# Thirteen small tensors moved behind the large ones in SBUF, and a pad before the mix buffers

## What was changed

Thirteen small tensors, 2,020 bytes of each partition in all, were declared between `w2_lo` and `h_hi`. They are now declared last, behind the attention's buffers, with `ident` and `ones` first among them. `x_sh` has 16,416 bytes of a partition, 128 x 128.25; a pad behind it rounds the address of `mixin` up to a multiple of 128. The sizes of all other large tensors are multiples of 128 bytes. No instruction is added, removed or reordered.

```diff
+LINE = 128
...
         w2_lo = sb(ctx, "w2_lo", [P, NF1, E], F32R)
 
-        params = sb(ctx, "params", [P, 5 * KT])
-        g_col, muk_col, mur_col, omk_col, omr_col = (params[:, i * KT:(i + 1) * KT] for i in range(5))
-        ident = sb(ctx, "ident", [P, P])
-        ones = sb(ctx, "ones", [P, P])
-        masks = sb(ctx, "masks", [P, 3, KB])
-        neg_half = sb(ctx, "neg_half", [P, NW_U])
-        var_e = sb(ctx, "var_e", [P, NW_U])
-        rstd = sb(ctx, "rstd", [P, NW_U])
-        top = sb(ctx, "top", [P, 2, H])
-        tot = sb(ctx, "tot", [P, 2, H])
-        top_d = sb(ctx, "top_d", [P, 4])
-        bias_d = sb(ctx, "bias_d", [P, 2, 4])
-        tot_d = sb(ctx, "tot_d", [P, 2, 4])
-
         h_hi = sb(ctx, "h_hi", [P, 2, N], F32R)
         h_lo = sb(ctx, "h_lo", [P, 2, N], F32R)
...
         x_sh = sb(L, "x_sh", [P, 2, KT, NMAX + 1])
+        sb(L, "before_mix", [P, (-nc.sbuf_base % LINE) // 4])
         mixin = sb(L, "mixin", [P, KT, NMAX])
         mix0_hi = sb(L, "mix0_hi", [P, KT, NMAX], F32R)
         mix0_lo = sb(L, "mix0_lo", [P, KT, NMAX], F32R)
...
         probT = sb(ctx, "probT", [P, 8 * GU])
+
+        ident = sb(ctx, "ident", [P, P])
+        ones = sb(ctx, "ones", [P, P])
+        params = sb(ctx, "params", [P, 5 * KT])
+        g_col, muk_col, mur_col, omk_col, omr_col = (params[:, i * KT:(i + 1) * KT] for i in range(5))
+        masks = sb(ctx, "masks", [P, 3, KB])
+        neg_half = sb(ctx, "neg_half", [P, NW_U])
+        var_e = sb(ctx, "var_e", [P, NW_U])
+        rstd = sb(ctx, "rstd", [P, NW_U])
+        top = sb(ctx, "top", [P, 2, H])
+        tot = sb(ctx, "tot", [P, 2, H])
+        top_d = sb(ctx, "top_d", [P, 4])
+        bias_d = sb(ctx, "bias_d", [P, 2, 4])
+        tot_d = sb(ctx, "tot_d", [P, 2, 4])
```

## The program it belongs to

```python
def attention(q, k, v):                     # 4 x 8 x 576 x 64
    # full attention over rows averaged by 4, repeated 4 times, plus
    # attention over keys at a distance under 4
    out_up = np.repeat(sm_attn(mean4(q), mean4(k), mean4(v)), 4, axis=2)
    scores = np.where(abs(pos[:, None] - pos[None, :]) < 4, scale * q @ k.T, -1e9)
    return out_up + softmax(scores) @ v

def layer1(x, g_ln, w_ch1, w_ch2):          # 512 -> 2048 -> 512
    xn = (x - mean(x)) / np.sqrt(var(x) + 1e-6) * g_ln
    return x + np.maximum(xn @ w_ch1, 0.0) @ w_ch2

def layer2(x, mu_k, mu_r, w_k, w_v, w_r):   # 512 -> 1024 -> 512
    xk = mu_k * x + (1 - mu_k) * x_prev     # x_prev: the token before
    xr = mu_r * x + (1 - mu_r) * x_prev
    k = np.maximum(xk @ w_k, 0.0)
    return sigmoid(xr @ w_r) * (k * k @ w_v)
```

## Baseline

| what | value |
| --- | --- |
| time, median of three runs | 793.51 us (793.47 to 795.19) |
| the profiled execution: its time, and its span | 796.8 us, 794.7 us |
| TensorE matmuls busy | 774.3 us (97%), 6,492 matmuls |
| weight loads busy | 704.4 us (89%) |
| VectorE, ScalarE, GpSimd busy | 54%, 35%, 29% |
| mean granted TensorE clock | 0.998 |
| L933 `h_hi` x `w_hi`, `h_lo` x `w_hi`, `h_hi` x `w_lo` | 313, 295, 294 ns, 512 of each |
| L916 `xc_hi` x `w_hi`, `xc_lo` x `w_hi`, `xc_hi` x `w_lo` | 305, 297, 296 ns, 512 of each |
| L986, three products | 401, 400, 399 ns, 144 of each |

### Its profile

One profiled execution on the slowest core, in us unless ns is written; L12 is line 12 of the kernel. 1 busy time (PEld: TensorE's weight loads), 2 busy tenths in 40 slices (PEclk: granted clock), 3 DMA queues, 4 the chain that ended last, 5 costly groups with the idle time before them and its releaser, 6 DMA issues.

```text
span 794.7 us, 15897 instructions
## 1 busy us (share of the span) xinstructions
PE 774.3 (97%) x6492; PEld 704.4 (89%) x6492; DVE 426.6 (54%) x781; ACT 274.3 (35%) x655; POOL 229.2 (29%) x268
## 2 busy tenths in 40 slices
PE   5799999999999999999999999999999999999998
PEld 4699999999999999999999999997888888888886
DVE  5868653433543344543343432567477575666654
ACT  5665423222223223223222221455333434423322
POOL 4266654133343223334223212003111111111111
PEclk9999999999999999999999999999999999999999
DMA  9992450220440121351010002612003002010010
GB/s 179 223 278 45 92 105 6 49 63 2 85 88 30 25 42 47 52 93 42 14 25 31 4 11 95 250 59 83 1 0 107 1 8 73 1 54 0 1 54 26
DMA packets 115912, 48.49 MB, mean 61 GB/s; under 512 B 95616, under 2 KB 104832, under 8 KB 115840
## 3 DMA queue, kind: packets, MB, share of 16 engines
q1 hardware_dynamic: 115840, 47.49, 23.9%
HBM read 38.03 MB, written 9.44 MB: 60 GB/s over the span
## 4 chain that ended last, share of the span: by engine, by line
PE 95%; DVE 2%; ACT 1%; issue 1%; DMA 0%; POOL 0%; POOLq 0%; SPq 0%
PE psY L933 27%; PE psH L916 27%; PE psY L986 12%; PE psH L967 12%; PE psA L949 6%; PE psA L849 2%; PE psA L821 2%; PE psA L773 1%; PE psA L800 1%; PE psA L832 1%; PE psA L786 1%; PE psA L859 1%; DVE mixin L1468 1%; PE psA L875 0%; DMA k_first<-in_k_dram 0%
## 5 line engine op out<-in xcount | busy, mean ns | idle before, releaser
L1531 DVE SCALAR_TENSOR_TENSOR h_lo<-psH,h_hi 128x288 fp32r<-128x288 f32 x128 | 58.0, 453 | 224.7 <-ACT h_hi L1244 224.7
L933 PE MATMUL psY<-h_hi,w_hi 128*128 128x288 f32 x512 | 160.3, 313 | 0.0
L916 PE MATMUL psH<-xc_hi,w_hi 128*128 128x288 f32 x512 | 156.0, 305 | 2.8 <-DVE xc_lo L1406 2.8
L916 PE MATMUL psH<-xc_lo,w_hi 128*128 128x288 f32 x512 | 152.1, 297 | 0.0
L916 PE MATMUL psH<-xc_hi,w_lo 128*128 128x288 f32 x512 | 151.8, 296 | 0.0
L933 PE MATMUL psY<-h_lo,w_hi 128*128 128x288 f32 x512 | 150.8, 295 | 0.0
L933 PE MATMUL psY<-h_hi,w_lo 128*128 128x288 f32 x512 | 150.7, 294 | 0.0
L1244 ACT ACTIVATE h_hi<-psH 128x288 fp32r<-128x288 f32 x128 | 52.4, 410 | 239.0 <-PE psH L916 239.0
L747 POOL TENSOR_TENSOR relu_k<-relu_k 128x512 f32<-128x512 f32 (+1 forms) x40 | 38.6, 965 | 255.8 <-ACT relu_k L1207 255.8
L916 PEld LDWEIGHTS psH<-xc_hi,w_hi 128*128 128x128 f32 x512 | 97.3, 190 | 4.4 <-issue 3.1
L933 PEld LDWEIGHTS psY<-h_hi,w_hi 128*128 128x128 f32 x512 | 96.2, 188 | 5.5 <-issue 2.7
(11 more groups left out here) (171 smaller groups left out, 1372.1 us busy)
## 6 DMA issues: line engine op xcount, KB each, us to landing
w_raw<-in_moe_w_ch_dram SPq DMA_DIRECT2D x8, 1024.0 KB, 7.5
v_win<-in_v_dram SPq DMA_DIRECT2D x84, 56.0 KB
x_scratch<-x SPq DMA_DIRECT2D x8, 576.0 KB, 3.6
out_dram<-gate SPq DMA_DIRECT2D x18, 256.0 KB, 2.2
raw<-in_q_dram SPq DMA_DIRECT2D x112, 36.0 KB, 2.5
raw<-in_k_dram SPq DMA_DIRECT2D x96, 36.0 KB, 1.9
v_raw<-in_v_dram SPq DMA_DIRECT2D x12, 288.0 KB
x_sh<-x_scratch SPq DMA_DIRECT2D x3, 1026.0 KB, 5.9
```

Source lines behind the costliest of these rows:

```text
L916: ins = mm(psH[:, m % 2, 0:N], ws[a][:, kt, f * P:(f + 1) * P], xx[bb][:, kt], start=(kt == 0 and i == 0), stop=(kt == KT - 1 and i == 2))
L933: ins = mm(psY[:, d, 0:N], ws[a][:, f, d * P:(d + 1) * P], hs[bb][:, m % 2], start=(f == 0 and i == 0), stop=(f == NF1 - 1 and i == 2))
L1531: nc.vector.scalar_tensor_tensor(out=h_lo[:, m % 2], in0=psH[:, m % 2, 0:N], scalar=0.0, in1=h_hi[:, m % 2].bitcast(F32), op0=ALU.max, op1 ...
```

## A guess before measuring

The prediction took TensorE to bound the kernel, through the spacing of successive matmuls. From 793.5 us it took 9.5 for layer 1 and 2.6 for layer 2, giving 781.4, forecast as 782 us, range 776 to 790.

## Measured

Run time stayed within half a per cent, down by 0.3%.

After the change the kernel takes 791.54 us (median of 8 runs, 790.68 to 793.19), before it takes 793.99 us (8 runs beside them, 793.45 to 795.78): ratio 0.997, 95% interval 0.9959 to 0.9981, that is 2.45 us less, with 1.5 to 3.3 us as the bounds.

The account below looks back on a forecast made before the run.

Parts of the forecast that it names:

- TensorE sets the end: Whole kernel: TensorE is 95% of the chain of waits, 54% of the span in layer 1's two matmul lines.
- Unaligned operands are the slow ones: Layer 2, 12 matmuls of 512 columns: 2.75 us with an aligned mix buffer, 2.80 with an unaligned one or unaligned kh.
- 2.75 us is the speed of an aligned stretch: Layer 2, chunk 1 up-projections reading an aligned mix buffer: 12 matmuls of 512 columns, 229 ns each.
- Layer 1's 132 ns are a slow, unaligned speed: Layer 1, 3,072 matmuls of 288 columns: bound by columns; alignment gives 7.3 to 12.8 us, 9.5 taken.
- Layer 2 gives 2.6 us: Layer 2: 36 down stretches and 20 up stretches' worth, at 0.05 us each, give about 2.6 us.
- The way to the other side: Rival: relative buffer places matter; new ones collide more, 1 ns a matmul in layer 1, 796.5 us; slower given 0.06.

## Looking back

### Why the prediction was wrong

The forecast was 782 us, 11.5 us less than before; 791.54 us were measured, 2.45 us less. The main cause of the measured 2.45 us is the place of `kh`, the stationary operand of layer 2's down-projections, against the weights that stream past it: after the change both start at the same distance past a multiple of 256 bytes, and 12 matmuls of 512 columns take 2.72 us instead of 2.80. The kernel before with only `kh` and the two buffers behind it moved there, by 192 bytes, took 791.57 us against 794.01 for the kernel before beside it, as much less as the whole change; with a pad of 64 bytes, which also put `kh` on a multiple of 128 but at distance 128 from the weights (moving minus stationary address, within 256 bytes), it took 794.51 us against 795.50 and won nothing clear of noise (ratio 0.9992, interval 0.9979 to 1.0005), and the down-projections stayed at 2.80 us. TensorE alone, with no other engine at work, took 5.60 us for 24 such matmuls at the addresses before and 5.47 at those after.

- **TensorE sets the end.** Right: it is 95% of the chain of waits before and after.
- **Unaligned operands are the slow ones.** This was read from two speeds in layer 2, 2.75 us for 12 matmuls with an aligned mix buffer and 2.80 with an unaligned one. The two speeds were there and the reason was wrong. The mix buffer of the even chunks was aligned by the change and went from 2.80 only to 2.79 us. Another 128 bytes, which took it from distance 128 to 0 from the weights, brought 2.72 us and 1.1 us less in layer 2. With TensorE alone, all eight pairs of equal places tried, 32 and 32 among them, took 10.88 to 10.91 us for 48 matmuls, and the places 0 and 128, both multiples of 128, took 11.20.
- **2.75 us is the speed of an aligned stretch.** Wrong: it was 2.72, with 0.03 taken over from the slow stretch before it. Starts inside it were 228 to 236 ns apart for six matmuls and 226 to 227 for the rest, and all were 227 once `kh` was moved. The chain before already had 2.72 in it, for the gates of the odd chunks, and I did not ask why.
- **Layer 1's 132 ns are a slow, unaligned speed, as 0.46 ns a column equals that of slow stretches in layer 2.** This is the step that failed and cost the range: it put 9.5 us of gain on layer 1, and layer 1 became 0.7 us longer (12 matmuls of its up-projection took 1.681 us instead of 1.675). With every operand of layer 1 put back by 64 bytes and layer 2 left as after, it measured 1.673, and the kernel 792.49 us, nowhere near 9.5 us more than the 791.54 after the change. TensorE alone at the kernel's own addresses took 3.18 us before and 3.19 after for 24 such matmuls, and between 3.15 and 3.20 at every pair of places tried at 288 columns. Time divided by columns was the wrong figure to compare, as each matmul also has a part that does not grow with its columns: at distance 0, TensorE alone took 12 to 13 ns more than columns / 2.4 GHz with 288 columns (132 to 133 ns over 120), and 13.3 ns more with 512 (226.7 over 213.3). So 0.46 ns a column is the good speed at 288 columns and the bad one at 512. The rows before held a hint: from 256 columns (119 ns) to 288 (132 ns) a column costs 0.39 ns, and from 288 to 512 (233 ns) 0.45. It was no more than a hint, since that part is not the same at all widths: 14 ns at 256 and 17 at 448, 480 and 504, all at distance 0.
- **Layer 2 gives 2.6 us.** The terms add up to 2.8 (56 stretches at 0.05 us). Nearly the right size, 3.1 us measured, by luck, since the reason was another: the down-projections gave about 2.5 (0.079 us over 32 stretches of 12), the odd chunks' up-projections 0.4 by losing what they had inherited, the gates 0.2, and the even chunks' up-projections, in which I had counted on 0.05 us each, 0.1 in all. The last chunk, with 256 columns, gave its up-projections nothing.
- **The way to the other side:** the 0.05 us comes from where buffers lie to each other and not from alignment, and the new places cost 1 ns a matmul in layer 1. Its first half is what the runs showed, and I had set it against my forecast instead of building on it. Of its second half the direction was right, at 0.7 us / 1,536 matmuls of the up-projection = 0.5 ns; the down-projections of layer 1 did not change (1.68 us for 12), and the loss was too small to outweigh layer 2. Why the up-projections lose it is open.

The Trainium skill, page "TensorE: Matmul & The Clock Gate", section "Back-to-back issue gap", gives two figures at 512 columns: N / 2.4 + 2.5 ns, that is 216 ns, as the gap of a matmul by itself, and about 131 ns for a stream of pairs of weight load and matmul. Here, with a weight load before every matmul, it was 227 ns at best and 233 at bad distances, above both. The measurement decides. The Trainium skill, same page, section "What happens when you issue a matmul", gives streamed operand and weights a read port each, independent of one another; over 64 pairs of places with TensorE alone, the time did depend on where the two lie to each other (10.88 to 11.25 us for 48 matmuls).

### What to carry to other kernels

Where long fp32r matmuls each have their own weight load, look at the address of the moving operand minus that of the stationary one, within 256 bytes, before aligning anything by itself; here distance 0 made 512 columns 3% faster (at 288 columns nothing, at 484 it was 1% slower), and a pad of 192 bytes before one buffer gave as much as the whole change. Before carrying a gain per matmul to another size, do not compare times per column, since a part of each matmul does not grow with its columns; measure that size at both places, as a short run with TensorE alone did here. And a stretch that reads nothing of what moved can still change by 1%, because its first matmuls are slower behind a slow stretch.

### What the runs showed of the hardware

- With 512 columns the time of a matmul hangs on the distance of its two operands: 227 ns at distance 0, 229 at 64, 233 to 234 at 32, 96, 128, 160, 192 and 224 (TensorE alone, 64 pairs of places). Only the rest within 256 bytes counts: with the stationary operand at 128, the moving one at 384 and 640 gave 5.49 and 5.44 us for 24, and at 256 and 512 it gave 5.59 and 5.60. Why it is so, and why 64 is nearly as good as 0, stays open.
- It does not hold for other widths in the same way. At 288 columns the nine pairs of places tried lie within 1.6% (3.15 to 3.20 us for 24). At 484 the equal places were the slower ones (219 against 216 ns), at 504 the faster ones (227 against 233). At 496, distance 0 gave 220 ns and distance 128 gave 223.
- At the 1.2 GHz level the extra was not there: `kh` at its slow place gave starts 426 to 427 ns apart in the kernel before, which is 512 / 1.2 with nothing added, and 233 ns at 2.4 GHz, 20 ns above 512 / 2.4. With `kh` at distance 0 (layer 1 put back) the starts at the 1.2 GHz level lie the same 426 to 427 ns apart. With 288 columns they were 240 ns apart at that level, 288 / 1.2.
- A stretch of 512-column matmuls behind a slow one had its first six starts 228 to 236 ns apart and the rest 226 to 227 (kernel before); behind a fast one all were 226 to 227 (the same kernel with `kh` moved by 192 bytes).
